# Attention scores: from fp32 matmuls on the loaded q and k to three one-pass matmuls on high and low parts

**Profiler page.** How to read it: one execution, slowest core, us unless ns; L and a number is a source line. 1 busy time by engine, 2 the same in 40 slices (tenths; PEclk the granted TensorE clock), 3 DMA queues, 4 the chain that set the end, 5 groups by cost and what they waited for, 6 DMA issues and landing times.

```text
span 1093.7 us, 19624 instructions
## 1 busy us (share of the span) xinstructions
PE 990.3 (91%) x7702; PEld 850.4 (78%) x7702; DVE 725.3 (66%) x1602; ACT 426.0 (39%) x881; POOL 204.8 (19%) x322
## 2 busy tenths in 40 slices
PE   5658999999963589999998997999999999899998
PEld 2126666666643589999998997999999999788887
DVE  7946777777757669788784656768778687812210
ACT  6745776776652211111113554242322313422210
POOL 0014455455546021111101001121111210000000
PEclk9967999999996789999998998999999999999999
DMA  6840644525233001203043321223121222743321
GB/s 222 251 147 1 182 139 120 163 73 167 90 86 139 1 20 63 83 20 106 1 156 107 98 66 44 81 90 107 43 96 74 61 87 85 272 144 108 133 86 39
DMA packets 79819, 110.80 MB, mean 101 GB/s; under 512 B 8816, under 2 KB 50416, under 8 KB 79728
## 3 DMA queue, kind: packets, MB, share of 16 engines
q1 hardware_dynamic: 79728, 109.56, 30.8%
HBM read 67.97 MB, written 41.56 MB: 100 GB/s over the span
## 4 chain that ended last, share of the span: by engine, by line
PE 61%; DVE 6%; issue 1%; ACT 1%; DVEq 0%
PE mlp_bank L1225 40%; PE mlp_bank L1263 14%; PE mlp_bank L1245 7%; DVE t_lo L955 2%; DVE u_lo L950 1%; ACT u_hi L1089 1%; DVE u_r L999 1%; DVE u_r L974 0%; ACT t_hi L1095 0%; DVE u_v L983 0%; DVE u_u L980 0%; DVE t_sums L807 0%; DVE t_sums L805 0%; DVE t_sums L804 0%; DVE dn_l L1012 0%
## 5 line engine op out<-in xcount | busy, mean ns | idle before, releaser
L1225 PE MATMUL mlp_bank<-t_hi,u_hi 128*128 128x288 f32 x1176 | 355.2, 302 | 48.2 <-DVE u_lo L950 23.2
L1225 PE MATMUL mlp_bank<-t_hi,u_lo 128*128 128x288 f32 x1176 | 352.4, 300 | 0.0
L1225 PE MATMUL mlp_bank<-t_lo,u_hi 128*128 128x288 f32 x1176 | 351.3, 299 | 0.0
L1225 PEld LDWEIGHTS mlp_bank<-t_hi,u_hi 128*128 128x128 f32 x1176 | 226.1, 192 | 52.0 <-DVE u_lo L950 23.9
L1225 PEld LDWEIGHTS mlp_bank<-t_lo,u_hi 128*128 128x128 f32 x1176 | 226.7, 193 | 0.0
L1225 PEld LDWEIGHTS mlp_bank<-t_hi,u_lo 128*128 128x128 f32 x1176 | 226.3, 192 | 0.0
L1102 ACT COPY u_p<-mlp_bank 128x288 f32<-128x288 f32 x84 | 33.3, 396 | 299.3 <-PE mlp_bank L1225 299.3
L459 DVE CUSTOM_DVE_ANT_0 at_prob<-at_score,ai_bias 128x576 f32<-128x576 f32 x128 | 91.9, 755 | 49.6 <-PE at_score L588 49.6
L588 PE MATMUL at_score<-ai_qkv 64*128 64x288 f32 x640 | 106.6, 454 | 19.9 <-DVE at_low L459 14.6
L588 PEld LDWEIGHTS at_score<-ai_qkv 64*128 64x128 f32 x640 | 59.9, 198 | 66.7 <-DVE at_low L459 45.5
L435 POOL TENSOR_SCALAR at_prob<-at_prob,at_rinv 128x576 f32<-128x576 f32 x128 | 93.9, 746 | 93.2 <-DVE at_rinv L469 93.2
(11 more groups left out here) (98 smaller groups left out, 1610.7 us busy)
## 6 DMA issues: line engine op xcount, KB each, us to landing
ai_qkv<-in_qkv SPq DMA_DIRECT2D x16, 928.0 KB, 5.3
scratch_g<-u_r SPq DMA_DIRECT2D x24, 576.0 KB, 2.8
g_raw<-scratch_g SPq DMA_DIRECT2D x9, 1536.0 KB, 6.7
scratch_bias<-bias_out SPq DMA_DIRECT2D x36, 295.5 KB, 3.3
scratch_h<-u_r SPq DMA_DIRECT2D x12, 576.0 KB, 2.9
h_raw<-scratch_h SPq DMA_DIRECT2D x8, 864.0 KB, 4.6
ai_bias<-scratch_bias SPq DMA_DIRECT2D x16, 288.0 KB, 4.0
u_raw<-in_moe_w SPq DMA_DIRECT2D x36, 128.0 KB, 3.0
```

Source lines behind the costliest of these rows:

```text
L1225: last = nc.tensor.matmul(to, w[:, which, kt], t[c][:, which, kt], start=(kt == 0 and s == 0), stop=(kt == 1 and s == 2))
```

**Timings so far.**

| what | value |
|---|---|
| time, median of 3 | 1095.66 us |
| the profiled execution: its time, its span | 1095.52 us, 1093.7 us |
| the 100 us from 150 to 250 us (inside attention): TensorE busy | 47.88 + 48.37 us |
| VectorE busy there | 38.06 + 38.24 us |
| ScalarE busy there | 35.20 + 34.90 us |
| GpSimd busy there | 25.68 + 25.51 us |
| TensorE clock granted there | 1.00 |
| TensorE busy and its clock, 75 to 100 us | 20.04 us, 0.61 |
| ScalarE copy of 128x288 (L1102), of 128x512 (L522) | 396 ns, 584 ns |

**Task.**

```python
# q, k, v: (4, 8, 576, 64)
scores = np.matmul(q, k.transpose(0, 1, 3, 2)) / np.sqrt(64)
x = (log1p(abs(i - j)) / log1p(max(i, 1)))[..., None]
bias = np.maximum(x @ w1 + b1, 0.0) @ w2              # hidden width 32, one value per head
scores = scores + bias.transpose(2, 0, 1)[None]
attn = np.exp(scores - np.max(scores, axis=-1, keepdims=True))
attn = attn / (np.sum(attn, axis=-1, keepdims=True) + 1e-09)
x = tokens(np.matmul(attn, v))                        # (2304, 512)
h = maximum(x @ w1m, x @ w2m, x @ w3m) @ w_outm       # d_ff 768
out = (sigmoid(h @ w_gate) * (h @ w_val)) @ w_out2    # d_ff 1536
```

**Change tried.** A unit's k and q (1216 columns) are loaded apart from v. ScalarE copies them to a tile of type fp32r (the high part), one copy for each unit; GpSimd subtracts that from the loaded values in four pieces of 304 columns (the low part). The score of each half and head is now the sum of three fp32r matmuls, high by high, low by high and high by low, the two heads in turn. There are two buffers for each part. Before the first step both copies of units 0 and 1 and the four pieces of unit 0 stand in the engines' programs.

```diff
     def load(self, sp, u):
-        sp.dma_start(self.qkv[i][:], self.qkv_dram[u // self.B, u % self.B]).then_inc(self.loaded[i], 16)
+        sp.dma_start(self.qkv[i][:, 0:self.QK], self.qkv_dram[u // self.B, u % self.B, :, 0:self.QK]).then_inc(self.loaded[i], 16)
+
+    def load_v(self, sp, u):
+        i = u % self.LOADS
+        sp.dma_start(self.qkv[i][:, self.QK:], self.qkv_dram[u // self.B, u % self.B, :, self.QK:]).then_inc(self.v_loaded[i], 16)
...
+        qk_hi = [given.carried.place(f"at_qk_hi{i}", [P, QK], given.carried.acts_at[0] + i * QK, F32R) for i in range(2)]
+        qk_lo = [given.carried.place(f"at_qk_lo{i}", [P, QK], given.carried.acts_at[0] + (2 + i) * QK, F32R) for i in range(2)]
...
                 if u and u + 2 < UNITS:
+                    sp.wait_ge(scored, 2 * TILES * u)
+                    given.load(sp, u + 2)
                     sp.wait_ge(summed, 2 * u)
-                    given.load(sp, u + 2)
+                    given.load_v(sp, u + 2)
...
+            def qk_low(u, n):
+                own = slice(n * QK // 4, (n + 1) * QK // 4)
+                if n == 0:
+                    pool.wait_ge(qk_hi_done, u + 1)
+                    wait(pool, scored, 2 * TILES * (u - 1))
+                nc.gpsimd.tensor_tensor(qk_lo[u % 2][:, own], given.qkv[u % given.LOADS][:, own],
+                                        qk_hi[u % 2][:, own].bitcast(F32), ALU.subtract).then_inc(qk_lo_done, 1)
...
+            for n in range(4):
+                qk_low(0, n)
             add_eps(0, 0)
             norm(0, 0)
             add_eps(0, 1)
...
                     if later(u, i, 2):
                         add_eps(*later(u, i, 2))
+                    if u == 0 and i < 2:
+                        qk_low(1, 2 * i)
+                        qk_low(1, 2 * i + 1)
+                    if u + 2 < UNITS and i > 0:
+                        qk_low(u + 2, i - 1)
...
+            def qk_high(u):
+                act.wait_ge(loaded[u % given.LOADS], 16 * (u // given.LOADS + 1))
+                wait(act, scored, 2 * TILES * (u - 1))
+                nc.scalar.copy(qk_hi[u % 2][:], given.qkv[u % given.LOADS][:, 0:QK]).then_inc(qk_hi_done, 1)
+
+            qk_high(0)
+            qk_high(1)
             exps(0, 0)
             exps(0, 1)
...
                     take_lower(u, i)
+                    if u + 2 < UNITS and i == 1:
+                        qk_high(u + 2)
...
             def scores(u, i):
-                e = u % given.LOADS
                 if i == 0:
-                    pe.wait_ge(loaded[e], 16 * (u // given.LOADS + 1))
+                    pe.wait_ge(qk_lo_done, 4 * u + 4)
                 wait(pe, biased, count_biased(u, i, 0) - 1)
+                hi, lo = qk_hi[u % 2], qk_lo[u % 2]
+                at = EDGE if i == 0 else S + P * (i - 1)
                 for half in range(2):
-                    cols = slice(HALF * half, HALF * half + HALF)
-                    for a in range(2):
-                        rows = slice(D * a, D * a + D)
-                        queries = q_rem[e][rows] if i == 0 else q[e][rows, P * (i - 1):P * i]
-                        last = nc.tensor.matmul(score[a][:, half, 0:HALF], queries, k[e][rows, cols], start=True, stop=True)
-                        if half:
-                            last.then_inc(scored, 1)
+                    for n, (q, k) in enumerate(((hi, hi), (lo, hi), (hi, lo))):
+                        for a in range(2):
+                            rows = slice(D * a, D * a + D)
+                            last = nc.tensor.matmul(score[a][:, half, 0:HALF], q[rows, at:at + P], k[rows, HALF * half:HALF * half + HALF],
+                                                    start=(n == 0), stop=(n == 2))
+                            if half and n == 2:
+                                last.then_inc(scored, 1)
 
             def product(u, half, k0, k1):
                 e = u % given.LOADS
+                if k0 == 0 and half == 0:
+                    pe.wait_ge(given.v_loaded[e], 16 * (u // given.LOADS + 1))
```

More of the change, by code:

```diff
@@ L275, in __init__ @@
         self.bias_stored = [sem(f"bias_stored{i}") for i in range(carried.OUTS)]
+        self.QK = S + FULL * P + P
         self.loaded = [sem(f"loaded{i}") for i in range(self.LOADS)]
+        self.v_loaded = [sem(f"v_loaded{i}") for i in range(self.LOADS)]
         self.bias_loaded = [sem(f"bias_loaded{t}") for t in range(self.TILES)]
@@ L300, in sync @@
             self.load(sp, u)
+            self.load_v(sp, u)
     def last_bias(self, sp, tiles):
@@ L328, in attention @@
         sb, ps, sem = space.sb, space.ps, space.sem
-        ident, bias, k, q, q_rem, v = given.ident, given.bias, given.k, given.q, given.q_rem, given.v
+        ident, bias, v, QK = given.ident, given.bias, given.v, given.QK
         loaded, bias_loaded = given.loaded, given.bias_loaded
@@ L342, in attention @@
         outp = ps("out", [P, 512])
+        qk_hi = [given.carried.place(f"at_qk_hi{i}", [P, QK], given.carried.acts_at[0] + i * QK, F32R) for i in range(2)]
+        qk_lo = [given.carried.place(f"at_qk_lo{i}", [P, QK], given.carried.acts_at[0] + (2 + i) * QK, F32R) for i in range(2)]
+        EDGE = S + FULL * P
+        qk_hi_done = sem("qk_hi_done")
+        qk_lo_done = sem("qk_lo_done")
         padded = sem("padded")
```

**Outcome.** New time over old: 1.0197, so slower.

| | before | after |
|---|---|---|
| time, median | 1096.12 us (1094.65 to 1099.32) | 1118.27 us (1116.51 to 1119.62) |
| ratio, with its 95% interval | | 1.0197 [1.017, 1.0224] |
| span of the profiled execution | 1093.7 us | 1116.4 us |

The kernel became 22 us slower where 17 us less were forecast, and the time lies outside the range of 1070 to 1095. Nearly all of it is lost in attention: of the 22.7 us by which the two spans differ, 21.1 are there when the main run of the first feed-forward layer starts, at 395.17 us before and at 416.24 after. That run takes 178.25 us before and 178.48 after.

The account below looks back on a forecast made before the run. Attention was taken to be bound by TensorE where the change acts. From 1095.7 us, minus 26 for shorter score bursts, plus 4 for waits and 5 for the start, came 1079 us, between 1070 and 1095.

Parts of the forecast that it names:

- one sentence of the forecast: In attention, ScalarE copies 1216 columns per unit in an estimated 1.2 us; busy 35 of 50 us, it has room.
- The gain on TensorE: In the score bursts, six pairs at about 0.124 us take 0.75 us, 0.33 less a step, 26 us over 80 steps.
- the loop of scores and their read: In attention, TensorE waits for VectorE's read of the scores before the next scores; a shorter burst shortens this limit too.
- 4 us for waits of GpSimd on the copy: In attention, GpSimd's first piece waits for ScalarE's copy and stands ahead of the next scaling: 4 us taken off.
- The start: Before the first scores, a copy and four pieces, 1.2 + 3.5 us, are exposed: 5 us more.
- The rival named in the forecast: In attention, GpSimd scales the probabilities late, steps stay at 2.94 us, exposed start makes 1101 us; slower given 0.13.

**Why the prediction was wrong.**

The direction was wrong, and the step that failed is one sentence of the forecast: ScalarE copies q and k in 1.2 us a unit and has room for it, because it is busy for 35 of 50 us. The main cause of the 22 us lost is that this copy waits for a load that is issued late, with the exponentials behind it: 24.9 us of waiting in three units. The copy's length was right (1.21 us). What was missed is what the copy waits for. In every fourth unit but the last, the queue first issues 15 bias transfers, 8.2 us of issuing in the one looked at, and then the load of q and k, which takes 5.8 us to land. Before the change the first to want such a load were the scores, 9.5 us after its issue. Now the copy wants it in step 1 of the unit in which it is issued, 3.2 us before the issue, and in ScalarE's program it stands ahead of the exponentials of the next tile. So ScalarE stood for 9.0, 7.65 and 8.27 us in three units, the exponentials, the sums and the scaling stood behind it, and TensorE was idle for 8.5 us and then ran at the lower clock (0.50) for a while. These units took 24.0, 21.6 and 22.3 us, where ordinary ones take 13.9. That is 26.2 us more than three ordinary units, and the units right behind them took some 3.6 us more.

This cause was shown, not only argued. With the load of q and k merely put ahead of the bias transfers, the kernel took 1091.5 us in place of 1118.3, 0.3% less than before the change; with the same load issued a unit sooner, still behind those transfers, 1086.8 us, 0.6% less. With all of the change but the one-pass matmuls, the three long units stayed (1129.1 us); with the loads apart alone they were absent (1095.4 us).

Point by point:

- The gain on TensorE, 0.33 us a step and 26 us in all, was too large. The forecast priced the twelve one-pass matmuls as six pairs, two heads side by side, at 0.124 us each. That was right in kind, but a burst takes 0.90 us and not 0.75: 0.133 us for a pair, and 0.24 for the first. The longer first pair is no effect of the change. Read pair by pair, the burst before had it too: 0.35 us until the second pair started, then 0.24 for each pair of two passes. The forecast divided the whole burst of 1.08 us by its eight records and left the extra 0.1 us out of the new burst, which is about two thirds of what its price lacks. That leaves 0.18 us a step, 14 us over 80 steps. With the copies and subtractions made only once, the units were 13.9 us, no shorter than with them, so this is the whole gain of the shorter burst.
- That a shorter burst shortens the loop of scores and their read as well was right: units went from 14.8 to 13.9 us, five times 0.18.
- The forecast added 4 us for waits of GpSimd on the copy. In ordinary units they cost nothing: 13.9 us with and without them. With the load a unit sooner GpSimd still waited 1.3 us a unit for the copy (19.6 us in 15 waits), within its slack. The slack is not large, though: with the copy and the pieces two steps later ordinary units took 14.9 us, since the next unit's scores then waited 1.0 us for the pieces.
- The start, a copy and four pieces before the first scores, was put at 5 us. With unit 0 scored from the loaded q and k by fp32 matmuls, the first scaling came 4.0 us sooner (75.9 against 79.9 us, where other kernels with the same start had 78.1 and more) and the time fell by 4.6 us (1086.8 to 1082.2): about right.
- The rival named in the forecast, GpSimd held by the copy so that steps stay at 2.94 us, had the right engine chain but not the cause: nothing holds ordinary steps, and in three units ScalarE is held for 7.7 to 9.0 us by a transfer, and GpSimd behind it. At 1101 us it was too mild, too.

With the right burst and without the 4 us for waits, the forecast's sum would have been 1096 - 14 + 5 = 1087 us, 9 us below the kernel before. The kernel that loads a unit sooner took 1086.8 us, and 7.9 us less than the kernel before on the same chip. The change was worth a little, and its queue order lost more than that. With the start mended too, the kernel took 1082.2 us, 1.1% less than before the change (ratio 0.9889, with a 95% interval from 0.9869 to 0.9909).

**What to carry to other kernels.**

A new reader of a loaded buffer moves the deadline of its transfer: find the earliest instruction that now asks for the data, and look in the issuing queue at what stands ahead of the transfer, in the unusual rounds (here one unit in four) and not in an average one. An engine with room to spare by its busy share can still stop everything, when an instruction that waits for a transfer stands ahead of work on the critical path. To find such a loss, list the length of every round: an average of the attention part would have shown it slower by 8%, the list shows 13.9 us beside 24.0.

**What the runs showed of the hardware.**

- Matmuls on the two row halves ran side by side whether the heads stood in turn or three by three: 0.90 us for twelve in both orders. A pair took no longer than one matmul on all the rows: the pairs start 0.13 us apart, and the first feed-forward layer's matmuls of the same 288 columns on 128 rows follow each other at 0.135 us (1326 in 178.48 us). The Trainium skill, TensorEngine Tiling (Array Packing), section "Key Properties", says that tiles operate independently; this case's trace agrees, with these numbers.
- At the full clock the first pair of a burst takes 0.23 or 0.24 us until the next starts, in one burst of each unit 0.20 or 0.21, and the others take 0.13. The fp32 burst of the kernel before had a longer first pair too (0.35 us, then 0.24). Why was not tested.
- At the lower clock (0.50) the same pairs took 0.41 and 0.24 us, so a burst took 1.6 us in place of 0.90.
- After a stand of 8.5 us, TensorE's granted clock was 0.50 (1.2 GHz), and the matmuls of a first pair lasted 0.61 us in place of 0.40.
- The 15 bias transfers, of 16 to 288 KB, took 8.2 us to issue one after another on SyncE's queue, and the 608 KB of q and k behind them landed 5.8 us after their own issue.
